# VectorE makes the low part of a token tile before it adds the late results of the tile two further on

**Profile.** One profiled execution on the slowest core, in us unless ns is written; L12 is line 12 of the kernel. 1 busy time (PEld: TensorE's weight loads), 2 busy tenths in 40 slices (PEclk: granted clock), 3 DMA queues, 4 the chain that ended last, 5 costly groups with the idle time before them and its releaser, 6 DMA issues.

```text
span 895.3 us, 15518 instructions
## 1 busy us (share of the span) xinstructions
PE 829.9 (93%) x4660; PEld 704.9 (79%) x4661; DVE 510.1 (57%) x959; ACT 368.2 (41%) x622; POOL 556.5 (62%) x373
## 2 busy tenths in 40 slices
PE   4899999999998399999999999999975999999994
PEld 3688888888887397979788888879744788888883
DVE  5888888888885773524343434334366454444451
ACT  2877877877875321322121111112433044442110
POOL 7667567476550688946363544446854699996484
PEclk9999999999999599999999999999986999999998
DMA  7854753853796577745354443435784677776332
GB/s 156 256 155 118 241 158 98 248 169 87 272 418 232 166 254 244 257 140 179 127 171 136 157 150 125 152 113 154 226 288 139 150 230 235 230 251 188 118 105 105
DMA packets 79030, 165.61 MB, mean 185 GB/s; under 512 B 27980, under 2 KB 28748, under 8 KB 77966
## 3 DMA queue, kind: packets, MB, share of 16 engines
q1 hardware_dynamic: 45822, 76.97, 27.9%
q10 hardware_dynamic: 26192, 65.54, 22.8%
q0 software_dynamic: 6976, 22.57, 7.9%
HBM read 107.00 MB, written 58.05 MB: 184 GB/s over the span
## 4 chain that ended last, share of the span: by engine, by line
PE 85%; DVE 5%; issue 3%; ACT 2%; DMA 2%; POOL 1%; SPq 0%; POOLq 0%; ACTq 0%; DVEq 0%
PE banks L1651 6%; PE banks L1649 6%; PE banks L1650 6%; PE banks L1688 6%; PE banks L1690 6%; PE banks L1689 6%; PE banks L1445 6%; PE banks L1632 5%; PE banks L1633 5%; PE banks L1634 5%; PE banks L1467 4%; PE banks L1468 4%; PE banks L1436 3%; PE banks L1437 3%; PE banks L1413 3%
## 5 line engine op out<-in xcount | busy, mean ns | idle before, releaser
L898 POOL TENSOR_TENSOR arena<-raw_ring,arena 128x1024 fp32r<-128x1024 f32 x124 | 293.7, 2404 | 188.7 <-ACT arena L1109 188.1
L1109 ACT ACTIVATE arena<-raw_ring 128x1024 fp32r<-128x1024 f32 x128 | 133.7, 1058 | 376.4 <-POOL arena L898 154.7
L1279 DVE TENSOR_TENSOR arena<-banks,arena 128x384 fp32r<-128x384 f32 x192 | 99.2, 544 | 20.2 <-ACT arena L1038 20.2
L1273 DVE TENSOR_REDUCE top<-banks 128x1 f32<-128x768 f32 x96 | 91.2, 950 | 21.0 <-PE banks L1437 20.3
L1649 PE MATMUL banks<-arena 128*104 128x512 f32 x256 | 102.6, 401 | 0.0
L1038 ACT ACTIVATE arena<-banks 128x384 fp32r<-128x384 f32 x192 | 85.0, 489 | 40.9 <-PE banks L1445 39.4
L1650 PE MATMUL banks<-arena 128*104 128x512 f32 x256 | 100.4, 392 | 0.0
L1688 PE MATMUL banks<-arena,split 128*128 x240 | 96.5, 402 | 3.1 <-DVE split L629 2.0
L563 DVE COPY tokens_and_shared<-banks 104x512 f32<-104x512 f32 x32 | 22.1, 692 | 126.9 <-PE banks L1651 126.9
L1690 PE MATMUL banks<-arena,split 128*128 x240 | 93.9, 391 | 0.0
L1689 PE MATMUL banks<-arena,split 128*128 x240 | 93.7, 390 | 0.0
(11 more groups left out here) (222 smaller groups left out, 1577.7 us busy)
## 6 DMA issues: line engine op xcount, KB each, us to landing
raw_ring<-in_moe_w ACTq DMA_DIRECT2D x125, 512.0 KB, 4.0
rows_by_slot<-arena SPq DMA_DIRECT2D x14, 960.0 KB
results_by_slot<-arena SPq DMA_DIRECT2D x11, 832.0 KB
raw_ring<-in_q SPq DMA_DIRECT2D x40, 192.0 KB, 3.6
raw_ring<-in_k SPq DMA_DIRECT2D x40, 192.0 KB, 4.0
results_by_slot<-tokens_and_shared SPq DMA_DIRECT2D x32, 208.0 KB
rows_by_slot<-arena SPq DMA_DIRECT2D x5, 1028.0 KB
tokens_and_shared<-rows_by_slot SPq DMA_DIRECT2D x24, 208.0 KB
```

The costliest lines, as they stand in the source:

```text
L898: gp.tensor_tensor(arena[:, lo:lo + PIECE], ring[:, slot * PIECE:(slot + 1) * PIECE], arena[:, hi:hi + PIECE].bitcast(F32), ALU.subtract). ...
L1109: act.activation(arena[:, hi:hi + PIECE], ring[:, slot * PIECE:(slot + 1) * PIECE], ACT.Copy).then_inc(w_high, 1)
```

**Starting point.**

| what | value |
|---|---|
| median of 3 runs | 896.14 us (895.25 to 898.0) |
| profiled execution: its own time, its span | 897.08 us, 895.3 us |
| mean granted TensorE clock | 0.965 |
| busy: PE, DVE, ACT, POOL | 93%, 57%, 41%, 62% |
| chain that ended last, by engine | PE 85%, DVE 5%, issue 3%, ACT 2%, DMA 2%, POOL 1% |
| late additions (L1384) | 12, from 651.8 to 671.5 us, median 752 ns |

**Reference program.**

```python
def reference(...):
    attn_out = _attn_ref(...)                       # 2 x 8 heads, 768 tokens, 64 channels
    x = attn_out.transpose(0, 2, 1, 3).reshape(1536, 512)
    x = _moe_ref(x=x, ...)                          # out = w0*y0 + w1*y1 over the two chosen experts
    return _moe2_ref(x=x, ...)                      # the second router reads the finished x

def _moe2_ref(x, w_gate, w1, w2, capacity):
    logits = x @ w_gate                             # [1536, 8]
    expert_idx = np.argmax(logits, axis=1)
    ...                                             # dispatch by expert, relu(x @ w1) @ w2, gate, combine
```

**Patch.** VectorE's loop over the tiles of the second gap runs the same instructions in another order. Before, the additions of tiles 0, 1 and 2 come first, and from then on the low part of tile t stands behind the addition of tile t+2. After, the low part of tile t stands ahead of the addition of tile t+2. Additions 0 and 1 still come first, and the last two low parts are alone in either order. No other engine's program changes.

```diff
                     combine(0)
                     combine(1)
                     for t in range(NT):
+                        low_turned(dve, z, t)
                         if t < NT - 2:
                             combine(t + 2)
-                        low_turned(dve, z, t)
                 route(dve, s, z)
```

**Estimate beforehand.** TensorE bounds the kernel nearly everywhere, but in the second gap waits for tiles paced by late gathers up to about 666 us. At most 2.1 us gained less 0.2 us gives 1.9 us: 894.2 us, range 892.3 to 896.3.

**After the run.** Change in run time: -0.32%.

| | median of 20 runs | range |
|---|---|---|
| before | 896.31 us | 895.25 to 899.9 |
| changed | 893.98 us | 891.64 to 896.58 |

The ratio changed to before is 0.9968, 95% interval 0.9958 to 0.9978: faster by 0.3%, small but clear of 1. The profiled execution of the changed kernel took 894.35 us with a span of 892.6 us (before 897.08 and 895.3 us), at a mean granted clock of 0.969.

A forecast was written before the change was run, and what follows sets the result against it.

The forecast's parts named there:

- Step 1: Second gap up to about 666 us: late gathers set the pace; product of tile 4 can run near 661 us.
- The 1.97 us that I read as lost: TensorE's loss before the product of tile 4 at 663.34 us, its low part waiting behind the addition of tile 6.
- Step 2: Transpose of tile 8 can begin near 667.0 us, not 669.07: 2.1 us at most, less 0.2 us, gives 1.9 us.
- The term of 0.2 us: Taken off the gain because later transfers or additions, up to 0.68 us later behind a low part, bind again.
- full behind 666 us: Gathers are ahead there and TensorE is busy 4.00 us in 4.00, at half its clock.
- Step 4: TensorE's half clock, now 10 us: shorter bounds the gain at about 3.5 us; later and over last tiles gives 897.0 us.
- two ways to matter: Full clock kept for part of the 10 us, gain to about 3.5 us; or half clock over last tiles and routing, 897.0 us.

**Why the prediction was right.**

**The main cause: VectorE works in order, and the change took a foreign transfer out of the way of the low parts.** Before, the low part of tile t was behind the addition of tile t+2, and that addition waited for its late results. The products of TensorE waited 4.5 us for low parts; after the change 1.0 us, of which 0.8 us are the first product's at the start of the gap. In three traces of the old order with the transfers waited for it was 4.0 to 4.5 us, in three of the new order 1.0 to 1.1 us. The measured times follow: with the low part behind the addition three further on the ratio to the kernel before was 1.0017 (1.0001 to 1.0032), behind the one two further on 1, and ahead of it 0.9968 (0.9958 to 0.9978), in a second measurement 0.9974 (0.9959 to 0.9989). The plainest evidence is two pairs of runs, all four with a GpSimd subtraction held behind the additions. With the transfers waited for, the new order took 891.52 us and the old 895.44 us. With the additions reading x itself in place of the late results, and so waiting for no transfer, the new order took 903.54 us and the old 901.78 us (1.0071, 1.0056 to 1.0087, against 1.0050, 1.0036 to 1.0065): the gain was gone, or even a small loss. So it is the wait in front of the low part that costs, not the 0.75 us of the addition. The second pair also routes its tokens otherwise and holds the subtraction behind the transfers too, equally in both orders, and why the new order should be 0.2% slower there is open.

**Step 1, what is on the path.** I said that the late transfers set the pace up to 666 us, and that the product of tile 4 could start near 661 us, without the transfer of tile 6. In the first profile of the changed kernel it started at 660.11 us, but there the transfers of tiles 4 to 8 had landed when their additions came due, so the stall was absent and this start proves little: the addition of tile 6 began at 659.98 us without a wait, so the old order would have been held up little. In a second profile of the changed kernel the stall is there: the product of tile 4 ran at 661.34 us, the addition of tile 6 began at 662.22 us, when its transfer landed, and its transpose at 663.03 us, where the kernel before had come to it at 664.63 us. That is the step as I forecast it. The 1.97 us that I read as lost is the idle time of the weight load; the matmuls of that product were idle for 1.73 us. Transfers still cost time after the change: from the last copy of the first mixture to the routing took 23.86 to 27.22 us in the six traces with waits for them, 21.38 and 20.64 us in the two without.

**Step 2, the size.** I said that the transpose of tile 8 follows its addition at once and not 2.13 us later, so at most 2.1 us come forward, and took off 0.2 us for later transfers: 894.2 us. Measured was 893.98 us, 2.33 us under the median of before; the ratio says 2.0 to 3.8 us (0.2% to 0.4% of 896 us). The transpose of tile 8 did follow 0.18 us behind its addition (0.05 us in the second profile, but 1.02 us with the subtraction held). The term of 0.2 us was far too small: transposes waited 4.0 to 4.7 us for additions after the change and 1.5 us before, and TensorE, which I took to be full behind 666 us, was busy for 3.10 of 4.00 us from 667 to 671 us. Both kinds of wait together fell by only 0.9 us between the profiles of the kernel before and of the changed one (6.0 to 5.1 us), less than the measured gain. So the direction and its cause are borne out and the size was partly luck. How the removed wait turns into 2 to 3 us of time these traces do not settle. The chances were 0.62 for within 0.3% and 0.33 for faster by more; 0.32% lies on the border, with the interval on both sides of it.

**Step 3, what I did not see: GpSimd.** ScalarE rounds a piece of the next weights right behind the copy of tile 7, and GpSimd then subtracts. Before, this ran from 669.88 to 672.25 us and held up only the last addition. With the tiles earlier it ran from 664.95 to 667.29 us, and the addition of tile 9, begun 0.10 us after the subtraction's start, ended 0.55 us after its end, at 667.84: 2.79 us instead of 0.74. In a second trace of the changed kernel it was tile 10's, begun at 668.38 and ended at 670.42, again 0.55 us behind the subtraction's end at 669.87. And before the change the last addition took 1.34 us and ended at 672.80, 0.55 us behind 672.25:

```profile
669.88 2.37 POOL L898 TENSOR_TENSOR arena<-raw_ring,arena 128x1024 fp32r<-128x1024 f32 x1 [7.04 <-ACT arena L1109]
671.46 1.34 DVE L1384 SCALAR_TENSOR_TENSOR tokens_and_shared<-tokens_and_shared,gates 128x512 f32<-128x512 f32 x1
```

With the subtraction held until the additions were done no addition took more than 0.754 us. The Trainium skill, page "SBUF — State Buffer", section "Who interferes with whom", says that a VectorE instruction with two SBUF inputs contends with a GpSimd instruction that reads SBUF, and that the one that comes second blocks until the first is done. The traces agree: the addition reads two SBUF tensors and stops; the low part (line 375), which reads one from PSUM and one from SBUF, kept its 0.68 to 0.69 us in every trace, also at 670.85 us in the kernel before and at 667.77 us in the second trace of the changed one, while the subtraction ran. In time this cost is not shown: with the subtraction held the ratio was 0.9958 (0.9940 to 0.9976) against 0.9968 without the hold, each to its own runs of the kernel before: too close to tell. In the old order the hold was worth nothing (0.9998, 0.9982 to 1.0014).

**Step 4, the clock.** I gave the half clock two ways to matter: less of it for a gain of up to 3.5 us, or a later stretch of it over the last tiles for 897.0 us. It did move. Before, TensorE was at half its clock from 663 to 673 us; in the changed kernel's profile its matmuls were slow from 654 to 657 us (1.03 and 1.20 us for a product in place of 0.65), at the full clock from there to 667 us, and at half again behind an idle time of 2.57 us. But the place differs between executions of one kernel as well: the second trace of the changed kernel had products of 1.03 and 1.20 us from 655 to 658 us and of 0.63 to 0.64 us from 660 us on, through all the later tiles. So neither way can be put down to the change.

**What to carry to other kernels.**

On an engine that works in order, put the work whose inputs are there ahead of work that waits for a transfer, above all where another engine waits for the former; read the order from who waits for whom, and not from the busy share, for VectorE was not full. When work moves earlier, look for what it now meets: here an addition with two SBUF inputs took 2.79 us in place of 0.74 because GpSimd's subtraction ran. Add up all waits and not only the one that the change removes, for here 3.5 us went from one and 2.6 us came back in another. And for an effect of some 2 us where landings and clock differ by as much from run to run, take the size from the ratio over many runs, never from two spans, and test the cause by taking the suspected wait away in both orders.

**What the runs showed of the hardware.**

An addition with two SBUF inputs that begins during a GpSimd subtraction of two SBUF tensors ended 0.55 us after the subtraction in all three cases seen, where alone it takes 0.74 us; that it did most of its work behind the subtraction is my reading. The other way round the subtraction pays, in the one case seen: with an addition begun 0.09 us ahead of it it took 2.87 us in place of 2.34. The late transfers of one unchanged program, the changed kernel, landed so differently that VectorE waited for one of them in one execution (0.7 us, tile 9) and for two in another (1.5 us, tiles 6 and 8), the latter beginning 1.1 and 1.7 us later behind the last copy.
